# Moving a W' block split, a VectorE sum, and two matrix products within fixed instruction orders

### Which function is being tuned?

```python
p_packed = sm_attn(p, k, v)                  # 8 batches, 8 heads, 32 packed rows
x = sm_attn(q, p_packed, p_packed)           # (4608 tokens, 512)
h = x @ w_in                                 # 512 -> 2048
P = a[0] + a[1] * h + a[2] * h**2 + a[3] * h**3
Q = 1.0 + abs(b[0]) * abs(h) + abs(b[1]) * h**2
y = (P / (Q + 1e-6)) @ w_out                 # 2048 -> 512
h = y @ w_in2                                # 512 -> 1024
e = exp(h - max(h)); solu = h * e / (sum(e) + 1e-9)
out = (solu - mean) / sqrt(var + 1e-6) * g_ln @ w_out2   # 1024 -> 512
```

### What was edited?

It makes three moves. The split of W' block 3 goes from step 4 to the end of the attention's instruction lists, ahead of step 4's own work on ScalarE and VectorE. In the second block VectorE's `u2` goes ahead of the three small instructions of `inverse`, in all couples but the last. In couple 3, TensorE's products 5 and 2 go ahead of the output of a whole tile, which had stood ahead of both.

```diff
@@ attention, scalar @@
         early["reciprocal"](act, 2)
+        early["block_hi"](act, 3)
@@ attention, vector @@
         early["back"](dve, 2)
+        early["block_lo"](dve, 3)
@@ rational_block, splits_at @@
-        if s < FP:
-            return [(0, 3, 0), (0, 3, 1)] if s == EARLY else []
@@ solu_norm_block, tensor, step @@
-            first, second = is_couple(c, j, 1), is_couple(c, j, 2)
+            first, second, third = (is_couple(c, j, n) for n in (1, 2, 3))
...
             elif second:
                 output(pe, c, j, 1, 2, front)
-            else:
+            elif not third:
                 output(pe, c, j, 0, 2, every)
             wait_for(pe, c12_ready, u - 1)
             product(pe, 5, bank_c, y_sums(j, 1), w_diffs(1), True)
             pe.wait_ge(p1_out, u)
             product(pe, 2, bank_a, y_block(t, 1), w_block(1, 0), False)
+            if third:
+                output(pe, c, j, 0, 2, every)
             pe.wait_ge(u2_ready, u)
@@ solu_norm_block, vector, step @@
             if is_couple(c, j, 1):
-                inverse(dve, c, j, 1)
                 dve.wait_ge(w_diff_ready, 4)
                 u2(dve, c, j)
+                inverse(dve, c, j, 1)
                 variance(dve, c, j, 1)
...
             weighted(dve, c, j, 1, 1)
-            inverse(dve, c, j, 1)
             if is_couple(c, j, LAST):
+                inverse(dve, c, j, 1)
                 low(dve, c, j, 1, 2)
...
             u2(dve, c, j)
+            inverse(dve, c, j, 1)
```

### Where does the old version spend its time?

How to read it: one execution, slowest core, us unless ns; L and a number is a source line. 1 busy time by engine, 2 the same in 40 slices (tenths; PEclk the granted TensorE clock), 3 DMA queues, 4 the chain that set the end, 5 groups by cost and what they waited for, 6 DMA issues and landing times.

```text
span 1163.7 us, 22820 instructions
## 1 busy us (share of the span) xinstructions
PE 1117.4 (96%) x8480; PEld 999.4 (86%) x8480; DVE 1006.0 (86%) x1634; ACT 877.2 (75%) x1370; POOL 448.3 (39%) x332
## 2 busy tenths in 40 slices
PE   5788889999999999999999999999999999999998
PEld 3455559999999999999999999998788888888887
DVE  6987889999999999999999999998767676776771
ACT  4677898888888888888888888866756666675673
POOL 3755543343343433433434334345524334343200
PEclk9989999999999999999999999999999999999999
DMA  9999963210212122112121121121453635445441
GB/s 340 375 357 405 352 238 104 85 40 29 86 49 76 33 64 86 39 46 69 50 76 50 47 86 40 57 74 57 145 177 127 193 118 180 144 149 170 130 157 46
DMA packets 94544, 149.69 MB, mean 129 GB/s; under 512 B 10992, under 2 KB 58096, under 8 KB 94448
## 3 DMA queue, kind: packets, MB, share of 16 engines
q1 hardware_dynamic: 94448, 148.41, 37.9%
HBM read 91.23 MB, written 57.15 MB: 128 GB/s over the span
## 4 chain that ended last, share of the span: by engine, by line
PE 87%; DVE 5%; ACT 3%; issue 2%; DMA 2%; POOL 0%; SPq 0%; DVEq 0%; ACTq 0%; POOLq 0%
PE ps_y L73 12%; PE ps_y L75 12%; PE ps_y L74 11%; PE ps_h L73 6%; PE ps_h L75 6%; PE ps_h L74 6%; PE ps_o L75 5%; PE ps_o L74 5%; PE ps_o L73 5%; PE ps_h L1562 4%; PE ps_h L1564 4%; PE ps_h L1563 4%; PE ps_turn L395 2%; PE ps_s L412 1%; PE ps_s L467 1%
## 5 line engine op out<-in xcount | busy, mean ns | idle before, releaser
L1088 POOL TENSOR_TENSOR den<-den,h_abs 128x576 f32<-128x576 f32 x128 | 224.2, 1752 | 380.8 <-ACT den L1041 380.8
L73 PE MATMUL ps_y<-g_hi,wout_hi 128*128 128x288 f32 x1024 | 303.2, 296 | 1.6 <-ACT wp_out L579 1.6
L74 PE MATMUL ps_y<-g_lo,wout_hi 128*128 128x288 f32 x1024 | 302.1, 295 | 0.0
L75 PE MATMUL ps_y<-g_hi,wout_lo 128*128 128x288 f32 x1024 | 301.1, 294 | 0.0
L73 PEld LDWEIGHTS ps_y<-g_hi,wout_hi 128*128 128x128 f32 x1024 | 191.8, 187 | 1.9 <-ACT wp_out L579 1.9
L75 PEld LDWEIGHTS ps_y<-g_hi,wout_lo 128*128 128x128 f32 x1024 | 192.9, 188 | 0.0
L74 PEld LDWEIGHTS ps_y<-g_lo,wout_hi 128*128 128x128 f32 x1024 | 192.1, 188 | 0.0
L73 PE MATMUL ps_h<-x_hi,wp_hi 128*128 128x288 f32 x512 | 152.7, 298 | 1.2 <-DVE wp_lo L1103 1.1
L74 PE MATMUL ps_h<-x_lo,wp_hi 128*128 128x288 f32 x512 | 151.4, 296 | 0.0
L75 PE MATMUL ps_h<-x_hi,wp_lo 128*128 128x288 f32 x512 | 150.8, 295 | 0.0
L1035 ACT ACTIVATE h_abs<-ps_h 128x576 f32<-128x576 f32 x128 | 83.3, 651 | 82.8 <-PE ps_h L75 82.6
(11 more groups left out here) (174 smaller groups left out, 2490.0 us busy)
## 6 DMA issues: line engine op xcount, KB each, us to landing
wp_scratch<-wp_out SPq DMA_DIRECT2D x32, 512.0 KB, 6.9
wp_lo<-wp_scratch SPq DMA_DIRECT2D x32, 512.0 KB, 4.2
c_scratch<-terms SPq DMA_DIRECT2D x32, 512.0 KB, 2.8
c_raw<-c_scratch SPq DMA_DIRECT2D x32, 512.0 KB, 4.4
k_main<-in_k SPq DMA_DIRECT2D x16, 576.0 KB, 8.7
q_main<-in_q SPq DMA_DIRECT2D x16, 576.0 KB, 8.2
v_main<-in_v SPq DMA_DIRECT2D x16, 576.0 KB, 7.8
y_scratch<-y_out SPq DMA_DIRECT2D x16, 576.0 KB, 3.3
```

Source lines behind the costliest of these rows:

```text
L73: pe.matmul(out, lh, rh, start=first, stop=False)
L74: pe.matmul(out, lh, rl, start=False, stop=False)
L75: return pe.matmul(out, ll, rh, start=False, stop=last)
L1088: pool.tensor_tensor(den[s % 3][:, :, :], den[s % 3][:, :, :], h_abs[:, :, :], ALU.mult)\
```

### How long did it take before?

| what | before |
|---|---|
| time, median of 3 runs | 1163.09 us |
| the profiled execution, its own time | 1165.48 us |
| its span in the profile | 1163.7 us |
| TensorE matmul busy | 1117.4 us (96%) |
| VectorE busy | 1006.0 us (86%) |
| ScalarE busy | 877.2 us (75%) |
| GpSimd busy | 448.3 us (39%) |
| TensorE on the chain that ended last | 87% |

### What happened to the run time?

The kernel now needs 2.0% more time.

| | before | after |
|---|---|---|
| time, median | 1163.86 us (6 runs, 1161.03 to 1173.13) | 1189.26 us (6 runs, 1181.02 to 1203.65) |
| ratio | | 1.0201 (95% interval 1.0163 to 1.0238) |
| the same kernels, measured again | 1163.56 us (12 runs) | 1187.03 us (4 runs), ratio 1.0198 (1.0170 to 1.0225) |

The change made the kernel 2.0% slower, 25.4 us by the first medians and 23.5 us by the second. The execution that was profiled first took 1203.65 us, more than 1.5% above the fastest of its kernel, and so the profile read here is that of the second measurement, which took 1187.06 us (span 1185.3 us). TensorE's matmuls are busy 1123.1 us in it, 5.7 us more than before; its share of the chain that ended last fell from 87% to 61%.

A forecast was written before the change was run, and what follows sets the result against it. TensorE was taken to bound the kernel from the first block on. Idle loss 4.2 plus clock 1.8 less 1.6 us of removed waits gave +4.4 us: 1167.5 us, range 1165.4 to 1169.2.

The forecast's parts named there:

- u2 ahead of the small instructions takes its waits off: Second block: product 7's 0.6 us of waits for u2 in two couples go, part of 1.6 us gained.
- Product 2 waits for ScalarE's copy, 6.3 us idle, 4.2 us lost: Couple 3: TensorE idles 6.3 us until product 1's copy ends at 836.34 us; product 7 begins 4.2 us late.
- The clock falls behind that wait, 1.8 us: Couple 3, behind the new wait: TensorE at half speed for some 3.4 us, entered in the sum as 1.8 us.
- The split of block 3 gains 1.1 us: Step 6: the split 4 us earlier removes TensorE's 1.1 us wait for W' block 3's low part.
- TensorE waits nowhere after couple 3, so nothing gives it back: After couple 3: TensorE has no waits there, so nothing recovers the time lost in couple 3; no separate size.

### Why was the prediction wrong?

The main cause of the 2% is that moving u2 ahead of the inverse put the inverse's two-column instructions beside GpSimd's `y_sum_lo`, the 2.4 us instruction that makes the low part of the operand sums. In 13 couples (3 to 15) one of them then took 2.0 to 2.4 us and not 0.16, and TensorE waited for the sum u3 (product 7's bank and the copy of product 1), which stands behind them on VectorE: 14.0 us in eleven waits. With this move alone the kernel took 19.6 us more. The prediction said slower and gave 1167.5 us; the kernel took 1189 us.

- **"u2 ahead of the small instructions takes its waits off" (part of 1.6 us gained): this step failed.** It priced this move by the 0.6 us of waits that it removes and put what it does to VectorE's other instructions at nothing, as if their lengths could not change. With this move alone the kernel took 1183.58 us against 1164.01, 19.6 us more. The `tensor_scalar` of the inverse rose from 209 to 915 ns on average and its `scalar_tensor_tensor` from 199 to 1316 ns, and TensorE waited 15.8 us for u3 in twelve couples, where it had not waited; behind two of these waits the clock fell to half and cost some 3.4 us more. With the same order and GpSimd's `y_sum_lo` held back until the inverse is done, the kernel took 1162.68 us and the two stood at 182 and 204 ns. In the whole change the same hold brought 1187.03 us to 1167.82. So it is the meeting with GpSimd that costs, not the order. The small waits for u2 did go, and with GpSimd held one for u3 of 0.3 us came in their place; such a gain is less than the measurement can show.
- **Why they meet in couple after couple.** In couples 3 to 15 of the kernel before, the inverse ended 0.06 to 0.29 us ahead of `y_sum_lo`, and u2 is 0.61 us from start to start. In the program order ScalarE's `y_sum_hi`, which releases `y_sum_lo`, stands behind VectorE's work on the couple's first tile, and the inverse behind that on the second, so both hang on one chain. That this keeps them together is argued from the order, not tested.
- **Which instructions are held up.** The long ones are a `tensor_scalar` and a `scalar_tensor_tensor` with both inputs in SBUF; the `tensor_scalar` of couple 5 lasted until 886.26 us where GpSimd's `y_sum_lo` ended at 886.23. The transposes ran beside GpSimd at their usual 1.2 us. The Trainium skill's page "SBUF — State Buffer", section "Who interferes with whom", says that a VectorE instruction with two SBUF inputs contends with a GpSimd instruction that reads SBUF, that one in a two-port mode, as `tensor_scalar` can be, contends with GpSimd too, that the shared port pair is locked for the whole instruction, and that one with a single SBUF input outside those modes is free of it. The trace agrees: the `scalar_tensor_tensor` with its two SBUF inputs was held up, and the transposes with their one were not. In which mode the `tensor_scalar` ran, no run here shows.
- **"Product 2 waits for ScalarE's copy, 6.3 us idle, 4.2 us lost": right.** With this order of couple 3 alone the wait was 5.8 us and the kernel 4.7 us slower (2.9 to 6.5 us by the interval).
- **"The clock falls behind that wait, 1.8 us": right, a little low.** In the whole change the matmuls behind the wait, 6.1 us there, ran at half clock (1.2 GHz) for 4.3 us of busy time, which costs 2.1 us. For both terms together 6.0 us were forecast, and with this move alone the second block grew by 5.4 us.
- **"The split of block 3 gains 1.1 us": the wait went, the gain did not stay.** With the split alone the kernel took 1165.77 us, not to be told from before. Two VectorE instructions of the first block began 0.17 and 0.27 us behind GpSimd's `den * h_abs` and took 1.93 and 2.00 us where they take 0.75; ScalarE's next copy of y came late, and TensorE waited 0.76 us for it and 1.4 us for a later one, whose cause was not traced. The prediction asked whether the moved results were still early enough, not what they would meet.
- **"TensorE waits nowhere after couple 3, so nothing gives it back": half right.** Nothing gave it back, but the same lack of slack turned VectorE's delay into TensorE's waits of up to 2.0 us. The delay was some 3 us in a couple where both instructions were long (2.35 and 1.01 us in couple 5, against 0.16 each).

The new waits (14.0 + 6.1 us) less those of before that the second block lost (1.7 + 0.6 us), with 2.1 us for the clock, make 19.9 of the 22.4 us by which the second block grew. A wait also costs some 0.16 us more than the idle time that the profile lists: in couple 5 two matmuls start at 888.31 and 890.51 us, 2.20 us apart where 0.23 is usual, and 1.81 us is listed. Nine waits more make 1.4 us of it, and about 1 us is left over.

### What carries over to other kernels?

Before moving an instruction on VectorE, look at what GpSimd runs at its old and its new time: here the neighbour and not the size set how long it took, and the old order rested on margins of 0.06 to 0.29 us. Where the two must be near one another, hold the engine with slack (here GpSimd, by one semaphore wait, at no cost that could be measured) rather than the one with none. Before filling a wait of TensorE with a later product, read when the copy that it needs is made: the 5.5 us of output matmuls had hidden it.

### What did the runs show of the hardware?

- A VectorE instruction on 128x2 elements, 0.16 us alone, took up to 2.36 us when it began just behind a GpSimd `tensor_tensor` of 2.4 us. Blocked were `tensor_scalar` and `scalar_tensor_tensor` on SBUF data. The reciprocal was not: 166 ns on average in 18, one of them at 886.29 us beside GpSimd's `y_lo`, under which the `scalar_tensor_tensor` 0.2 us later took 1.01 us.
- Of two such instructions the one that begins first goes through. In the first block of the kernel before, GpSimd's `den * h_abs` took 2.26 us where it began just behind VectorE's `den * g_hi` (245.19 and 244.78 us), which kept its 0.76 us. VectorE's next one with both inputs in SBUF, `wp_lo` at 245.45 us, began ahead of the end of `den * g_hi` and kept its 0.69 us too, so GpSimd stayed behind both; its shortest `den * h_abs` takes 1.40 us. With the split alone the order was the other way round at 210.69 us: GpSimd took 1.65 us and VectorE 2.00. The Trainium skill says the same on the page "SBUF — State Buffer", section "Who interferes with whom": "Issue order, not op shape, decides who blocks."
- A kernel can fall into such a meeting for a while and leave it. In the execution of 1203.65 us the long `den * g_hi` came ten times in a row, from 247.53 to 301.17 us, at 1.96 to 1.99 us each; in the profile of the second measurement one such long instance came, at 209.05 us.
- A wait of some 2 us can cost TensorE its clock or not. With u2 ahead of the inverse alone, the granted clock fell to 0.50 behind waits of 1.96 and 1.99 us; in the whole change it stayed at 1.00 behind one of 1.98 us (1065.63 us).
